# A long convolution by three transforms: the second one unrolled, with its elementwise work dealt out anew

### What is the reference?

```python
h_filt = (np.maximum(pos_emb @ w1, 0.0) @ w2) * window      # 12480 x 128
u = x * v                                                   # 2 x 12480 x 128
Uf = np.fft.rfft(u, n=2 * S, axis=1)
Hf = np.fft.rfft(h_filt, n=2 * S, axis=0)
y = np.fft.irfft(Uf * Hf[None], n=2 * S, axis=1)[:, :S, :]
x = x * y                                                   # 24960 x 128
h = x @ w_in                                                # d_ff = 2048
out = (np.maximum(h, 0) + alpha * np.minimum(h, 0)) @ w_out
```

### Which lines change?

The second transform's loops are unrolled in all engines. The filter's part of X goes through a small tile H (three blocks: -im, re, im), and both products read the rest of X from PSUM on VectorE. GpSimd does the single addition of Y, and waits for the split of step k+2 before it. ScalarE and VectorE also make the negated table, from the raw table; four raw tables are buffered in place of two. The first transform takes all 64 groups of u first and then the 32 of the filter; VectorE takes over the copies into the spill tile, SyncE all of the spill stores, and the kept part of A is laid out by k1.

```diff
# VectorE
-                    dve.tensor_tensor(Y[:, q, 0, :], P1[:, q, 0, :], P2[:, q, 1, :], ALU.subtract)
-                    dve.tensor_tensor(Y[:, q, 1, :], P1[:, q, 1, :], P2[:, q, 0, :], ALU.add)\
-                       .then_inc(y_ready[q], 1)
-                    dve.wait_ge(x_evac[p], uses(m + 1))
-                    dve.tensor_tensor(
-                        P1[:, p, :, :].rearrange("q r (b d) -> q r b d", b=B),
-                        signals(X, p)[:, :, 0:B, :],
-                        signals(X, p)[:, 0:1, B:B + 1, :].broadcast_to([128, 2, B, D]),
+            def split_low(k):
+                p = k % 2
+                dve.wait_ge(ah_ready, k + 1)
+                dve.tensor_tensor(like_slot(Al, k), in_slot(k), like_slot(Ah, k).bitcast(F32),
+                                  ALU.subtract).then_inc(al_ready, 1)
+                p, f = k % 2, k % TABLES
+                dve.wait_ge(fmh_ready, k + 1)
+                dve.tensor_tensor(fm[:, p, 1, :, :], fmr[:, f, :, :], fm[:, p, 0, :, :].bitcast(F32), ALU.subtract)
+                dve.tensor_tensor(fneg[:, p, 1, :], fm[:, p, 0, 1, :].bitcast(F32), fmr[:, f, 1, :], ALU.subtract)\
+                   .then_inc(fml_ready, 1)
+            def multiply(k):
...
+                dve.wait_ge(h_evac, k + 1)
+                if k >= 2:
+                    dve.wait_ge(y_ready, k - 1)
+                for x, r in ((P1, 0), (P2, 1)):
+                    dve.tensor_tensor(
+                        x[:, p, :, :].rearrange("q r (b d) -> q r b d", b=B),
+                        x_ps[:, p, r:r + 1, 0:NU].rearrange("q r (b d) -> q r b d", b=B).broadcast_to([128, 2, B, D]),
+                        H[:, p, 1 - r:3 - r, :].unsqueeze(2).broadcast_to([128, 2, B, D]),
+                        ALU.mult).then_inc(p_done, 1)
# GpSimd
-                    pool.tensor_tensor(fneg[:, q, :, :], zeros[:, :].rearrange("a (b c) -> a b c", b=2),
-                                       fm[:, q, 1, :, :].bitcast(F32), ALU.subtract)\
+                pool.wait_ge(p_done, 2 * (k + 1))
+                if k >= 2:
+                    pool.wait_ge(b_ready, k - 1)
+                pool.wait_ge(fml_ready, min(k + 3, K1))
+                pool.tensor_tensor(Y[:, p, :, :], P1[:, p, :, :], P2[:, p, :, :], ALU.add).then_inc(y_ready, 1)
# ScalarE
-                    act.activation(X[:, p, :, :], x_ps[:, p, :, 0:NSIG], ACT.Copy)\
-                       .then_inc(x_evac[p], 1)
+                act.activation(H[:, p, 1:3, :], x_ps[:, p, :, NU:NSIG], ACT.Copy)
+                act.activation(H[:, p, 0, :], x_ps[:, p, 1, NU:NSIG], ACT.Copy, scale=-1.0).then_inc(h_evac, 1)
+                act.activation(fm[:, p, 0, :, :], fmr[:, f, :, :], ACT.Copy)
+                act.activation(fneg[:, p, 0, :], fmr[:, f, 1, :], ACT.Copy, scale=-1.0).then_inc(fmh_ready, 1)
# ScalarE and VectorE, first transform
-                    ins = act.activation(sp_sb[:, e, :, at_signals], result[:, KEPT * 4:NP, :], ACT.Copy)
+                dve.tensor_copy(sp_sb[:, c % 2, :, j * G:(j + 1) * G],
+                                a_ps[:, gi % 4, :, KEPT * 4:NP].rearrange("q j k -> q k j")).then_inc(s_evac, 1)
# TensorE
+            for s in range(K1 + 2):
+                if s < K1:
+                    products(s)
+                if s >= 2:
+                    inverse(s - 2)
```

More of the change, by code:

```diff
@@ L50 @@
 ST1 = CG * 3
+NGR = NSIG // G
+UGR = NU // G
 PAIRS = (K1 + 1) // 2
@@ L59 @@
 NP = 2 * PAIRS * 2
+TABLES = 4
 WL = 4
@@ L172, in build @@
         xv_loaded = sems("xv_loaded", 4)
[L173 to L177, removed]
+        u_ready = sem("u_ready")
+        h_loaded = sems("h_loaded", 4)
+        a_ready = sem("a_ready")
+        a_evac = sem("a_evac")
+        s_evac = sem("s_evac")
         sp_stored = sems("sp_stored", 2)
@@ L181, in build @@
         im_loaded = sem("im_loaded")
[L182 to L195, removed]
+        fm_loaded = sems("fm_loaded", TABLES)
+        fmh_ready = sem("fmh_ready")
+        fml_ready = sem("fml_ready")
+        ah_ready = sem("ah_ready")
+        al_ready = sem("al_ready")
+        x_ready = sem("x_ready")
+        h_evac = sem("h_evac")
+        p_done = sem("p_done")
+        y_ready = sem("y_ready")
+        b_ready = sem("b_ready")
+        b_evac = sem("b_evac")
         b_stored = sems("b_stored", 2)
@@ L236, in grant @@
                 eng.sem_inc(s, value)
[L241 to L248, removed]
+        DONE = NGR
+        SP_STORED = NCK // 2 * PIECES * 16
         W_LOADS = 3 * WL + 1
         KTOT = [(K1 + 1) // 2, K1 // 2]
+        W_FROM = 2 * KEPT
         def at(g, n):
@@ L277, in k1_steps @@
[L277 to L310, removed]
@@ new lines, in store_spilled, with slot_of, in_slot @@
+                          .rearrange("q (s k) j -> q s (k j)", s=n)).then_inc(sp_stored[c % 2], 16)
+        def slot_of(k):
+            pair = k // 2
+            return pair if pair < KEPT else pair - RING
+        def in_slot(k):
+            w = NCK * 4 * CW
+            slot, rows = A[:, slot_of(k) * w:(slot_of(k) + 1) * w], slice(2 * (k % 2), 2 * (k % 2) + 2)
+            if k // 2 < KEPT:
+                return slot.rearrange("q (k j) -> q k j", k=4)[:, rows, :]
+            return slot.rearrange("q (c k j) -> q k c j", c=NCK, k=4)[:, rows, :, :]
@@ L326, in build, with like_slot, weight_piece @@
+        def like_slot(x, k):
+            if k // 2 < KEPT:
+                return x[:, k % 2, :, :]
+            return x[:, k % 2, :, :].rearrange("q r (c j) -> q r c j", c=NCK)
+        def weight_piece(s):
+            pair, when = (s - W_FROM) // 2, (s - W_FROM) % 2
+            return (pair, when) if 0 <= pair < WP else None
         block = ctx.enter_context(nc.Block())
@@ L355, in _, with load_x, load_mats @@
             load_pos(3, 0)
[L357 to L364, removed]
+            def load_x(u):
+                if u >= 4:
+                    sp.wait_ge(u_ready, u - 3)
+                sp.dma_start(xvb[:, u % 4, :, :, :], xv[u]).then_inc(xv_loaded[u % 4], 16)
+            def load_mats(k):
+                if k >= TABLES:
+                    sp.wait_ge(fml_ready, k - TABLES + 1)
+                sp.dma_start(fmr[:, k % TABLES, :, :], dft2[k]).then_inc(fm_loaded[k % TABLES], 16)
             sp.dma_start(d1[:, :], dft1).then_inc(d1_loaded, 16)
             for u in range(4):
-                load_x(0, u)
+                load_x(u)
             sp.dma_start(im[:, :], idft2).then_inc(im_loaded, 16)
-            for p in range(2):
-                load_mats(p, p, 0)
             LOOPED = (NCH - 4) // 4
@@ L381, in _ @@
                 store_h(c, c % 4, c // 4)
[L384 to L412, removed]
-                sp.dma_start(bd[k].rearrange("r b n d -> n (r b) d"),
[L414 to L442, removed]
+            def load_h(m):
+                if m < 4:
+                    sp.wait_ge(u_ready, UGR - 3 + m)
+                else:
+                    sp.wait_ge(a_ready, UGR + 2 * (m - 3))
+                sp.dma_start(xvb[:, m % 4, :, :, :].rearrange("a g t b -> a (g t) b"),
+                             hT[2 * G * m:2 * G * (m + 1), :].rearrange("j (a b) -> a j b", a=ROWS))\
+                  .then_inc(h_loaded[m % 4], 16)
@@ new lines, in _ @@
+            h_stores(sp)
+            for gi in range(NGR):
+                if gi + 4 < UGR:
+                    load_x(gi + 4)
+                elif gi % 2 and gi < UGR:
+                    load_h((gi + 4 - UGR) // 2 * 2)
+                    load_h((gi + 4 - UGR) // 2 * 2 + 1)
+                elif gi % 2 and (gi - UGR) // 2 + 4 < NH // G // 2:
+                    load_h((gi - UGR) // 2 + 4)
+                if gi >= ST1 and gi % 2:
+                    store_spilled(sp, gi // ST1 - 1, gi % ST1 // 2)
+                if gi == NGR - 3:
+                    sp.wait_ge(a_ready, UGR + 28)
+                    for k in range(TABLES):
+                        load_mats(k)
@@ new lines, in store_b, with reload @@
+            def store_b(k):
+                sp.wait_ge(b_evac, k + 1)
+                sp.dma_start(bd[k].rearrange("r b n d -> n (r b) d"),
+                             Bs[:, k % 2, :, :].rearrange("q r (b d) -> q (r b) d", b=B))\
+                  .then_inc(b_stored[k % 2], 16)
+            def reload(j):
+                n, w = NCK // 2, NCK * 4 * CW
+                sp.wait_ge(al_ready, 2 * (FIRST + j) + 2)
+                for h in range(2):
+                    at = (FIRST + j) * w + h * n * 4 * CW
+                    sp.dma_start(A[:, at:at + n * 4 * CW].rearrange("q (c k) -> q c k", c=n),
+                                 spill[h * n:(h + 1) * n, :, j, :].rearrange("c q k -> q c k"))\
+                      .then_inc(a_back[j // LOT], 16)
@@ L455, in load_weights @@
-                return part
-            for piece in range(PIECES):
[L459 to L462, removed]
-            for k in range(4, 6):
-                load_mats(k, k % 2, k // 2)
```

(238 more changed lines are left out.)

121 lines of the change are left out of this document (38 added, 83 removed).

### What does the profiler show before the change?

One profiled execution on the slowest core, in us unless ns is written; L12 is line 12 of the kernel. 1 busy time (PEld: TensorE's weight loads), 2 busy tenths in 40 slices (PEclk: granted clock), 3 DMA queues, 4 the chain that ended last, 5 costly groups with the idle time before them and its releaser, 6 DMA issues.

```text
span 1891.1 us, 31123 instructions
## 1 busy us (share of the span) xinstructions
PE 1741.3 (92%) x9518; PEld 1621.7 (86%) x9518; DVE 1162.8 (61%) x1988; ACT 902.5 (48%) x1773; POOL 315.0 (17%) x206
## 2 busy tenths in 40 slices
PE   7989777777677899999999999999999999999999
PEld 3888555555455799999999999999999999999999
DVE  4233789998988455555555555555555555555555
ACT  1676545545555244444444444444444444444444
POOL 0000577677778000000000000000000000000000
PEclk9899999999999899999999999999999999999999
DMA  7899334666522211111111111111111111111110
GB/s 247 249 322 326 109 91 125 175 178 171 142 84 78 88 39 39 55 57 43 39 39 55 57 43 39 43 52 55 43 39 48 56 48 43 39 55 57 43 40 13
DMA packets 163311, 168.42 MB, mean 89 GB/s; under 512 B 10946, under 2 KB 146428, under 8 KB 163292
## 3 DMA queue, kind: packets, MB, share of 16 engines
q1 hardware_dynamic: 157244, 155.80, 27.4%
q10 hardware_dynamic: 6048, 12.39, 1.8%
HBM read 110.87 MB, written 57.28 MB: 89 GB/s over the span
## 4 chain that ended last, share of the span: by engine, by line
PE 66%; issue 13%; POOL 9%; DVE 1%; POOLq 0%; DMA 0%; ACT 0%; SPq 0%; DVEq 0%
PE f_ps L694 10%; PE o_ps L709 10%; PE f_ps L695 10%; PE o_ps L710 10%; PE o_ps L708 10%; PE f_ps L696 10%; POOL P L563 7%; PE y_ps L689 3%; PE y_ps L688 3%; POOL fneg L556 1%; PE o_ps L701 1%; PE o_ps L702 1%; PE o_ps L700 1%; POOL w2s L580 0%; DMA pq<-bd 0%
## 5 line engine op out<-in xcount | busy, mean ns | idle before, releaser
L959 DVE SCALAR_TENSOR_TENSOR gl<-f_ps,gh 128x392 fp32r<-128x392 f32 x1024 | 579.8, 566 | 532.0 <-ACT gh L836 527.3
L836 ACT ACTIVATE gh<-f_ps 128x392 fp32r<-128x392 f32 x1024 | 510.7, 499 | 677.9 <-PE f_ps L696 669.4
L694 PE MATMUL f_ps<-zh,w1h 128*128 128x392 f32 x1024 | 354.3, 346 | 1.9 <-DVE zl L951 1.9
L709 PE MATMUL o_ps<-gl,w2h 128*128 128x392 f32 x1024 | 351.5, 343 | 0.0
L710 PE MATMUL o_ps<-gh,w2l 128*128 128x392 f32 x1024 | 350.4, 342 | 0.0
L695 PE MATMUL f_ps<-zl,w1h 128*128 128x392 f32 x1024 | 350.3, 342 | 0.0
L708 PE MATMUL o_ps<-gh,w2h 128*128 128x392 f32 x1024 | 349.7, 341 | 0.1
L696 PE MATMUL f_ps<-zh,w1l 128*128 128x392 f32 x1024 | 347.9, 340 | 0.0
L694 PEld LDWEIGHTS f_ps<-zh,w1h 128*128 128x128 f32 x1024 | 193.3, 189 | 2.1 <-issue 2.1
L695 PEld LDWEIGHTS f_ps<-zl,w1h 128*128 128x128 f32 x1024 | 192.7, 188 | 0.0
L696 PEld LDWEIGHTS f_ps<-zh,w1l 128*128 128x128 f32 x1024 | 192.7, 188 | 0.0
(11 more groups left out here) (70 smaller groups left out, 2134.7 us busy)
## 6 DMA issues: line engine op xcount, KB each, us to landing
xvb<-in_xv SPq DMA_DIRECT2D x64, 392.0 KB
bd<-Bs SPq DMA_DIRECT2D x91, 256.0 KB, 2.6
pq<-bd SPq DMA_DIRECT2D x124, 182.0 KB
A<-spill SPq DMA_DIRECT2D x36, 384.0 KB, 3.6
xgb<-in_xg SPq DMA_DIRECT2D x64, 196.0 KB, 3.4
out<-ob SPq DMA_DIRECT2D x64, 196.0 KB, 1.9
spill<-sp_sb ACTq DMA_DIRECT2D x42, 288.0 KB, 5.6
fmf<-in_dft SPq DMA_DIRECT2D x91, 128.0 KB, 2.1
```

Source lines behind the costliest of these rows:

```text
L694: pe.matmul(ps, w1h[:, w], zh[:, b, :], start=True, stop=False)
L709: pe.matmul(ps, w2h[:, j, :], gl[:, q, :], start=False, stop=False)
L836: act.activation(gh[:, j % 4, :], f_ps[:, j % 4, 0:T], ACT.Relu).then_inc(gh_ready, 1)
L959: dve.scalar_tensor_tensor(gl[:, j % 4, :], f_ps[:, j % 4, 0:T], 0.0, gh[:, j % 4, :].bitcast(F32), ALU.max, ALU.subtract)\
```

### How fast was the old version?

| what | before |
|---|---|
| median of 3 runs | 1894.66 us (1893.03 to 1897.92) |
| span of the profiled execution | 1891.1 us |
| PE / DVE / ACT / POOL busy | 1741.3 / 1162.8 / 902.5 / 315.0 us |
| first and last start of the x_ps matmuls | 199.0 / 615.1 us |
| DVE fm split, 256 wide | 431 ns |
| DVE P1, 512 wide, from X in SBUF | 961 ns |
| DVE Y halves, 256 wide each | 808 and 1331 ns |
| POOL fneg 256 wide / P2 512 wide | 1821 / 1591 ns |
| DVE ub, 512 wide, from SBUF | 692 ns |
| DVE gl, 392 wide, from PSUM and SBUF | 566 ns |
| ACT X / Ah / Bs / fm | 812 / 834 / 585 / 407 ns |
| ACT A and sp_sb evacuations of the first transform | 735 and 543 ns |

### What was expected?

Engine turns bounded the second transform's step, TensorE would next, and DMA the first transform. Second transform 422 to 313 us (gain 109), first at most 2 gained, last stage unchanged: 1785 us, range 1762 to 1830.

### Did it help?

Change in run time: -5.6%.

The changed kernel took 1788.76 us, the median of 4 runs (1785.64 to 1791.86), beside 1893.85 us for the kernel before on the same chip. The ratio is 0.9437, 95% interval 0.942 to 0.9454 (the two medians alone give 0.9445): 5.6% faster.

| stretch | before, us | after, us | difference |
|---|---|---|---|
| up to the first x_ps matmul (filter, first transform) | 199.0 | 219.9 | +20.9 |
| first to last start of the x_ps matmuls (second transform) | 416.1 | 294.2 | -121.9 |
| from there to the end of the span | 1276.0 | 1272.6 | -3.4 |
| span | 1891.1 | 1786.7 | -104.4 |

What follows compares the result with a forecast made beforehand.

Steps and rivals of the forecast that it cites:

- neither TensorE nor ScalarE set the step before: Second transform before the change: VectorE's and GpSimd's alternating work fills the 4.44 us step, while TensorE idles.
- TensorE becomes the limit at 3.1 to 3.2 us, 3.35 with waits: Second transform after the change: TensorE, back to back, bounds each step, against 3.0 us for VectorE and 2.7 for ScalarE.
- The allowance for waits: Second transform: waits lift the expected step from TensorE's 3.1 to 3.2 us to 3.35 us.
- One step length for all 91 steps: Second transform: every step was put at 3.35 us, so 91 x 3.35 + 8 = 313 us.
- The first transform gains up to 2 us: First transform: same bytes, DMA engines 96% busy; loading filter rows last gains no more than 2 us.
- unrolling might stall the engines on their code: Second transform: engines wait for unrolled code, over 1.3 us a step extra, giving about 1905 us; slower had chance 0.03.
- The last stage is unchanged: Last stage, after the second transform: the change was expected to leave it as it was.
- the gain of the second transform: Second transform: 313 us in place of 422, a gain of 109 us.
- The mechanism: Second transform: less VectorE work, and GpSimd's one addition runs beside the PSUM products; if they exclude each other, gain 60 us.

### Why was the prediction right in its total and wrong in two terms?

**The main cause.** The gain lies in the second transform, which went from 416.1 to 294.2 us, and its larger part comes because VectorE and GpSimd no longer take turns. In the kernel before, with both engines on operands in SBUF, a Y half took 1.67 us beside GpSimd's product and ended 0.28 us after it; the step was 4.44 us. In the changed kernel the addition on GpSimd and the two products that read PSUM lie side by side at 1.29 us each, and the step is 2.94 us. With the products fed from an SBUF copy they took 2.38 us, the second transform 367.8 us and the kernel 1862.37 us in place of 1788.76; with the addition moved beside VectorE's splits (which subtract the high part of table and data) the 256-wide split of the table, fm, took 1.49 us in place of 0.42, and the kernel 1841.83 us. So 73.6 of the 121.9 us hang on the PSUM reads. The other 48.3 us came even with the products in SBUF, where the engines still took turns: with less work between them, as GpSimd has one pass a step in place of two, and VectorE two 256-wide Y halves less for one product more. Written-out loops alone gave nothing. That the lighter work is what gave the 48.3 us is argued from the passes; no run took it apart. The Trainium skill, page "SBUF — State Buffer", section "SBUF: two separate sides", says that a VectorE operation with two SBUF inputs and a GpSimd operation that reads SBUF exclude each other on a shared pair of ports; with 1.67, 2.38 and 1.49 us for passes with two SBUF inputs beside a pass of GpSimd, the traces agree.

**That neither TensorE nor ScalarE set the step before: right.** With the elementwise passes out of the way TensorE did the same matmuls in 2.94 us, and ScalarE stood 0.66 us of the step waiting for TensorE.

**TensorE becomes the limit at 3.1 to 3.2 us, 3.35 with waits: right in kind, mis-sized.** The steady step is 2.94 us, with TensorE busy all the time. The prediction read 2.3 us for the products and 1.1 us for the inverse, 3.4 in all, and then put 3.1 to 3.2 without a sum. From start to start the products take 2.30 us (300.99 to 303.29) and the inverse 0.64 us (303.29 to 303.93): its recorded 1.02 us ends after the next products have started. The allowance for waits, some 0.2 us, was not needed in the steady part.

**One step length for all 91 steps: wrong.** The second transform, from the first to the last start of its products (about 90.5 steps), took 294.2 us. That is 3.25 us a step, because the last third is slower. In a pair of steps that also prepares the last stage's weights, ScalarE stands for GpSimd's small pass on a weight tile, w2s, and its next pass Ah, the high part of the data, comes behind it; VectorE's Al, the low part, and TensorE need that. The timeline of the changed kernel there:

```profile
426.88 1.30 POOL L469 TENSOR_TENSOR Y<-P 128x512 f32<-128x512 f32 x1 [1.73 <-DVE fneg L802]
...
428.13 0.45 POOL L475 TENSOR_TENSOR w2s<-w2t,oma 128x128 f32<-128x128 f32 x1
428.62 0.31 ACT L709 ACTIVATE w2h<-w2s 128x128 fp32r<-128x128 f32 x1 [1.92 <-POOL w2s L475]
428.84 0.83 ACT L680 ACTIVATE Ah<-A 128x768 fp32r<-128x768 f32 x1
...
429.70 0.96 DVE L797 TENSOR_TENSOR Al<-A,Ah 128x768 fp32r<-128x768 f32 x1 [1.37 <-ACT Ah L680]
```

ScalarE idles 1.92 us for w2s, VectorE then 1.37 us for Ah, and TensorE for Al. A pair takes 7.5 us there (GpSimd's additions at 423.86 and 431.36), 3.75 a step, so 32 such steps cost 32 x (3.75 - 2.94) = 26 us. That this wait is what slows the pair is read from the trace alone; no run took it away. The quick step and the slow third partly cancelled: 122 us came where 109 had been forecast.

**The first transform gains up to 2 us: wrong.** It lost: the second transform began 20.9 us later. The prediction took the DMA engines, 96% busy, for the limit, and so saw only bytes, which are the same; it put no price on the copy into the spill tile, which went to VectorE, in front of the pass that makes ub, the gated input that TensorE multiplies. TensorE then waited for ub, 25.4 us where it had been 2.0. In the middle of a chunk (12 groups, whose spilled part is stored together) VectorE made one ub every 1.62 us, always with a wait for ScalarE's copy ahead of it; before, a group took 1.53 us on average, all waits counted. And six times VectorE stood for a spill store, 24.4 us in all. The kernel before had six such waits too, 20.3 us, but on ScalarE, where they held TensorE up for 1.5 us only; on VectorE they held ub up. After such a wait the granted clock was 0.50 for some 4 us, a further cost that was not foreseen either. Sending the stores earlier removed all six waits and gave 10.5 us back; making ub ahead of the copy as well took the kernel to 1773.33 us. The second of these two gains, 4.9 us, is not certain, as the intervals overlap. The rest, about 10 us against the kernel before, went with 43.2 us in which VectorE waited for the input loads, and its cause is open. The Trainium skill, page "Trainium Kernel Development and Optimization", section "Key Constraints", says that all queues share the same 16 DMA engines and that several issuers save only issue time; the landing time of a spill store agrees, 5.6 us from ScalarE's queue before and 5.4 us from SyncE's after. So a slower landing is not what cost the time; that their place in the order of issue counts is shown by the 10.5 us.

**That unrolling might stall the engines on their code: it did not,** as far as the total tells. The kernel before, with the second transform unrolled and nothing else, took 1897.49 us, a ratio of 1.001 (0.9999 to 1.0021): no gain, and no loss that can be told from none. And TensorE of the changed kernel, unrolled, ran from 240 to 300 us without a gap.

**The last stage is unchanged: right,** within 3.4 us: 1276.0 and 1272.6 us from the last start of the second transform's products to the end.

In sum, 1785 us was forecast and 1788.76 came, but the gain of the second transform was put 13 us too small and that of the first 23 us too high. The mechanism was the right one; that the total is met within 4 us is in part luck.

### What carries over to other kernels?

Where VectorE and GpSimd take turns because both work on SBUF, look for the VectorE pass that can read PSUM instead, and place the other engine's pass beside that one: here a wait that only fixes the moment of an addition was worth 53 us. Don't take a stage with busy DMA engines for bound by bytes alone: moving a copy onto the engine that makes the next input puts a serial round into the pipeline, and a wait for a store that cost TensorE 1.5 us on one engine can hold it up on another. Matmul durations overlap, so a TensorE step is read from start to start.

### What was not expected of the hardware?

The turns of VectorE and GpSimd are not fair. In the kernel before with its second transform unrolled, the same 256-wide pass of GpSimd took 721 ns at the shortest and 4,219 ns at the longest. One of them began at 295.43 us, and six VectorE passes, which followed each other without a gap until 298.85 us, went by before it ended, at 299.44 us. In other turns a VectorE pass waited for GpSimd: a 256-wide pass took 1.67 us beside GpSimd's product, and 0.47 us elsewhere. So the duration of one such pass says little about its own cost. What decides who goes first, no run here shows.
